# Attention, MoE and MLP on one core: GpSimd's low part of q starts after both casts, and ScalarE copies the sink strips

### What is the reference?

```python
# attention: B, H, S, D = 2, 8, 768, 64; n_sink = 4; window = 128
scores = scale * np.matmul(q, k.transpose(0, 1, 3, 2))
keep = (pos[None, :] < n_sink) | ((rel >= 0) & (rel < window))
scores = np.where(keep, scores, -1e9)
a = np.exp(scores - np.max(scores, axis=-1, keepdims=True))
a = a / (np.sum(a, axis=-1, keepdims=True) + 1e-09)
attn = np.matmul(a, v)
# MoE: x (1536, 512), 8 experts, w1 (8, 512, 1024), w2 (8, 1024, 512)
expert_idx = np.argmax(logits, axis=1)
out[mask] = gate_w[mask, None] * (np.maximum(x[mask] @ w1[e], 0.0) @ w2[e])
# MLP: w_in (512, 2048), w_out (2048, 512)
h = x @ w_in
return np.maximum(0.01 * h, h) @ w_out
```

### Which lines change?

GpSimd waits for both casts of a head (q's and k's) before it subtracts q's low part; k's follows as before. The copy of the sink strips is made by ScalarE, behind the exponential of the next head's first tile, where VectorE made it behind the mask of that tile.

```diff
             def split_low(h):
                 s = h % 2
                 pool.drain()
-                pool.wait_ge(hi_done, 2 * h + 1)
+                pool.wait_ge(hi_done, 2 * h + 2)
                 pool.tensor_tensor(q_st[s][D:P, :], q_raw[s][D:P, :], q_st[s][D:P, :].bitcast(F32),
                                    ALU.subtract).then_inc(lo_done, 1)
                 pool.drain()
-                pool.wait_ge(hi_done, 2 * h + 2)
                 pool.tensor_tensor(k_lo[s][:, :], k_raw[s][:, :], k_hi[s][:, :].bitcast(F32),
                                    ALU.subtract).then_inc(lo_done, 1)
...
+            def sinks_gathered(h):
+
+                act.wait_ge(exp_done, (h + 1) * QT)
+                if h > 0:
+                    act.wait_ge(tr_done, 3 * h)
+                act.activation(p_sink[:, :, :], p_head[h % 2][:, 2:QT, P:KW], ACT.Copy).then_inc(sinks_done, 1)
...
                     if t + 2 < TILES:
                         exp_tile(*divmod(t + 2, QT))
+                    if i == 4:
+                        sinks_gathered(h)
                     if i in (2, 4, 5):
                         copy_group(3 * h + (2, 4, 5).index(i))
...
-            def sinks_gathered(h):
-
-                dve.wait_ge(exp_done, (h + 1) * QT)
-                if h > 0:
-                    dve.wait_ge(tr_done, 3 * h)
-                dve.tensor_copy(p_sink[:, :, :], p_head[h % 2][:, 2:QT, P:KW]).then_inc(sinks_done, 1)
...
                         mask_tile(h, i)
-                        if i == 0 and h > 0:
-                            sinks_gathered(h - 1)
                         if i == 2 and h > 1:
                             normed_head(h - 2)
...
-                sinks_gathered(NH - 1)
```

### What does the profiler show before the change?

One profiled execution on the slowest core, in us unless ns is written; L12 is line 12 of the kernel. 1 busy time (PEld: TensorE's weight loads), 2 busy tenths in 40 slices (PEclk: granted clock), 3 DMA queues, 4 the chain that ended last, 5 costly groups with the idle time before them and its releaser, 6 DMA issues.

```text
span 705.0 us, 10356 instructions
## 1 busy us (share of the span) xinstructions
PE 618.7 (88%) x3122; PEld 513.4 (73%) x3123; DVE 349.5 (50%) x730; ACT 288.1 (41%) x556; POOL 211.2 (30%) x248
## 2 busy tenths in 40 slices
PE   0878968877559999999999948999999999999996
PEld 0767857766447887887787736888878888788885
DVE  4867858692729425485926454333342222322222
ACT  0555645544128335466726433333242222322222
POOL 5866756541027424365635440000000000000000
PEclk9999989888569999999999977999999999999999
DMA  8698876716318713573934446000030000100001
GB/s 190 186 272 179 176 188 156 196 41 105 83 31 288 255 54 110 203 277 133 354 123 159 160 136 251 1 1 0 1 106 14 0 0 0 60 0 0 0 0 60
DMA packets 39936, 80.12 MB, mean 114 GB/s; under 512 B 5272, under 2 KB 15512, under 8 KB 39392
## 3 DMA queue, kind: packets, MB, share of 16 engines
q1 hardware_dynamic: 37104, 70.55, 34.5%
q0 software_dynamic: 2800, 9.19, 3.9%
HBM read 68.71 MB, written 11.02 MB: 113 GB/s over the span
## 4 chain that ended last, share of the span: by engine, by line
PE 44%; issue 19%; DVE 9%; POOL 9%; POOLq 7%; DMA 6%; ACT 3%; DVEq 2%; SPq 1%; ACTq 0%
PE bank L923 13%; PE bank L924 13%; PE bank L925 13%; DMA k_raw<-in_kT 5%; POOL x_blk L467 2%; DVE k_hi L1037 2%; POOLq L481 2%; POOL loB L513 2%; POOL loA L513 2%; PE bank L753 1%; POOL k_lo L412 1%; POOLq L489 1%; PE bank L725 1%; DVE s_m L1110 1%; PE bank L981 1%
## 5 line engine op out<-in xcount | busy, mean ns | idle before, releaser
L1474 DVE TENSOR_TENSOR g_sb<-g_sb,bank 128x512 f32<-128x512 f32 x48 | 33.0, 687 | 144.4 <-ACT g_sb L681 144.4
L681 ACT ACTIVATE g_sb<-bank 128x512 f32<-128x512 f32 x48 | 28.7, 598 | 149.1 <-PE bank L925 149.1
L923 PE MATMUL bank<-yT_hi,hiA 128*128 128x512 f32 x192 | 75.6, 394 | 1.5 <-DVE yT_lo L1465 1.5
L923 PE MATMUL bank<-hiB,gT_hi 128*128 128x512 f32 x192 | 75.3, 392 | 0.5 <-DVE gT_lo L1476 0.3
L924 PE MATMUL bank<-yT_lo,hiA 128*128 128x512 f32 x192 | 75.4, 393 | 0.0
L925 PE MATMUL bank<-yT_hi,loA 128*128 128x512 f32 x192 | 75.2, 392 | 0.0
L924 PE MATMUL bank<-loB,gT_hi 128*128 128x512 f32 x192 | 74.7, 389 | 0.0
L925 PE MATMUL bank<-hiB,gT_lo 128*128 128x512 f32 x192 | 74.7, 389 | 0.0
L567 ACT ACTIVATE p_head<-s_m,nmax 128x288 f32<-128x288 f32 (+1 forms) x96 | 47.2, 505 | 63.0 <-DVE nmax L1110 62.6
L1414 DVE TENSOR_TENSOR loB<-raw,hiB 128x512 fp32r<-128x512 f32 x64 | 55.0, 895 | 24.9 <-ACT hiB L612 24.6
L725 PE MATMUL bank<-ident,p_head 128*128 128x128 f32 x176 | 41.9, 315 | 23.2 <-ACT p_head L567 21.6
(11 more groups left out here) (227 smaller groups left out, 1366.3 us busy)
## 6 DMA issues: line engine op xcount, KB each, us to landing
raw<-in_w SPq DMA_DIRECT2D x32, 1024.0 KB, 6.3
k_raw<-in_kT SPq DMA_DIRECT2D x32, 224.0 KB, 4.8
q_raw<-in_qT SPq DMA_DIRECT2D x32, 192.0 KB, 4.4
raw<-in_w_in SPq DMA_DIRECT2D x4, 1024.0 KB, 4.9
raw<-in_w_out SPq DMA_DIRECT2D x4, 1024.0 KB, 9.0
v_sb<-in_v SPq DMA_DIRECT2D x16, 192.0 KB, 3.0
x_tokens<-x_pair SPq DMA_DIRECT2D x8, 384.0 KB, 7.1
y_in<-y_tokens SPq DMA_DIRECT2D x12, 256.0 KB, 4.0
```

Source lines behind the costliest of these rows:

```text
L923: pe.matmul(ps, lhs_hi, rhs_hi, start=first_, stop=False)
L1474: dve.tensor_tensor(g_sb[f % 2][:, :], g_sb[f % 2][:, :], g_ps[f % 2][:, :], ALU.max).then_inc(leaky_done, 1)
```

### How fast was the old version?

| | us |
|---|---|
| median of 3 runs | 712.55 |
| lowest, highest | 711.53, 716.58 |
| the profiled execution's own time | 706.73 |
| its span | 705.0 |
| mean granted clock of TensorE | 0.947 |
| busy PE, DVE, ACT, POOL | 618.7, 349.5, 288.1, 211.2 |

### Faster or slower?

Faster: a run takes 0.7% less time than it did.

| | before | after |
|---|---|---|
| median, us (20 runs each) | 712.11 | 706.83 |
| lowest to highest, us | 706.83 to 716.78 | 701.90 to 711.93 |
| profiled execution, us | 706.73 | 701.90 |
| span, us | 705.0 | 700.2 |
| mean granted clock of TensorE | 0.947 | 0.954 |

The ratio of the times is 0.993, 95% interval 0.9904 to 0.9957: 3 to 7 us less. VectorE lost 19.3 us of busy time, the program about 5 us.

A forecast was written before the change was run, and what follows sets the result against it. In the attention stage no engine was taken as full; loads pace two stretches. Five k_hi pieces (6 us) and strips (1 us) off, eight heads of 0.5 us (4 us) on: some 3 us off 712.55, 709.5 us, range 701 to 717.

The forecast's parts named there:

- The size of the cast's saving: VectorE's k cast beside GpSimd's q subtraction: 2.00 to some 0.65 us, 1.3 less in 15 later casts, 20 us in all.
- GpSimd's later pair: GpSimd's two low parts start later: k_lo ends 5.6 us after the q cast's start instead of 5.10, 0.5 later.
- What that costs: GpSimd's later pair on the chain: eight heads lose 0.5 us each, 4 us together.
- The k casts on the chain: About five k_hi pieces on the attention stage's chain, each worth 1.3 us, 6 us off in sum.
- The loads take back some of any gain: Waits for loads in the attention stage (11.34 us at 86.60) take back some of any gain; no size given.
- The strips: Strip copy moves from VectorE (0.23 us median, 0.62 where it meets loA) to idle ScalarE: 1 us off.
- The way to the slower side: GpSimd's late pair delays scores and casts in nearly all 16 heads, 0.5 us each: 719 us; no chance of its own.

### Why was the prediction right?

The prediction was 709.5 us, range 701 to 717, for 712.55, a gain of 3 us. Measured: 706.83 against 712.11, ratio 0.993 (0.9904 to 0.9957), a gain of 5.3 us, 3.1 to 6.8 by the interval. Direction and range held, and what happens to the cast of k was described rightly. Which part of the saved time reaches the end was not: the terms of the sum were placed almost wholly where a load covers them, gains and losses alike, and the largest part of the measured gain lies in a place that the sum did not name. That the total came out near is in part luck.

**The main cause.** GpSimd's subtraction on q starts one VectorE operation later, behind the cast of k, and what stood behind it on VectorE is free: in all heads but three the cast of k (0.62 us in the median of 16 instead of 2.01), and in head 15 in_place, a small operation of the routing (0.28 us instead of 1.84). With only the wait changed the kernel took 0.9939 of the time before (0.9914 to 0.9965), with the wait in heads 10 to 15 alone 0.9956 (0.992 to 0.9991), with the wait in heads 0 to 9 alone 1.0014 (0.9984 to 1.0045). The traces say where it counts. In us, one execution of each kernel, from the start of one head's q cast to that of another, and from head 15's to the row that ends the routing:

| kernel | head 10 to 13 | head 14 to 15 | head 15 to the end of the routing |
|---|---|---|---|
| before | 26.42 | 10.41 | 47.56 |
| wait in heads 0 to 9 alone | 26.38 | 10.41 | 47.95 |
| wait in heads 10 to 15 alone | 25.46 | 10.68 | 44.90 |
| wait in all heads | 25.06 | 10.67 | 44.50 |
| strips alone | 25.44 | 9.73 | 45.82 |
| both, the changed kernel | 23.34 | 9.98 | 44.34 |

Left out is the stretch from head 13 to head 14: it ends in a wait for head 14's load in all six kernels, 2.08 to 7.59 us, so what was gained in the first column is covered by it. Behind that wait the changed kernel gained 3.7 us, of 4.7 by which its routing ended sooner, and 3.2 of them lie behind head 15's q cast. From that cast to the next operation that fills x_pair (an earlier head's result), a stretch in which in_place was freed, it was 4.78 us instead of 6.60; the other 1.4 us, up to the end of the routing, are not traced to rows.

**The size of the cast's saving**, 2.0 to some 0.65 us for fifteen casts, 20 us of VectorE: the single cast right, the sum somewhat large. The sixteen casts took 27.0 us before and 10.7 after, 16.3 less, since three had not been held at all and some others only in part. VectorE's busy time fell from 349.5 to 330.2 us, but 7.1 us of that are the strip copies, which left it. The reason given was right: before, the q subtraction ended at 100.42 us (98.61 + 1.81) and the k cast 0.48 us later, though it had begun at 98.90. The cast stood still until GpSimd was done and then ran. The Trainium skill, page "SBUF — State Buffer", section "SBUF: two separate sides", says of the port pair that the two engines share that whoever starts first holds it for the whole instruction while "the other fully blocks"; the two rows agree.

**GpSimd's later pair**, k_lo 5.6 us after the start of the q cast instead of 5.1: right, 5.71 us. **What that costs**, 0.5 us in each of eight heads, 4 us together: too large. With the wait in heads 0 to 9 alone, where the casts gain and the pair comes later, the sum of both was 1.0 us of loss (0.0014 x 713.68), and its interval allows 3.2 at most. In the changed trace GpSimd does stand on the chain in most of the heads up to 8, and head 8's q cast starts at 77.1 us instead of 76.3, behind a wait of 1.29 us for its load that the kernel before did not have. But the q cast of head 10 waits for a load, 6.30 us before and 6.46 after, and starts at the same time in both. A delay in a stretch that ends in such a wait is covered by it.

**The k casts on the chain**, five at 1.3 us, 6 us: too large, for the same reason. The wait that covers the delay swallows the saving, and the chain of the kernel before has four k casts of more than 1 us that do not go on to k_lo, at 62, 99, 115 and 137 us. Only the last lies behind head 14's load. There the cast became 1.4 us shorter, but the sum left out what the later subtractions would meet instead: three small operations of the routing took 3.80 us where they had taken 1.86, and with the wait alone this head took 0.26 us longer than before. What made the wait worth 4.3 us all the same (3.1 in the late heads alone) is, by the traces, mostly head 15, where the cast had been 0.62 us all along.

**The loads take back some of any gain**: right. By this pair of traces head 14 could have begun 3.9 us sooner and began 1.0 us sooner; its wait grew from 2.08 to 4.92 us. The size is uncertain, for that wait differs between executions: it was 5.30 us with the wait in heads 0 to 9 alone, where the heads from 10 on are as before. With the weight piece ahead of it in the queue cut to an eighth the wait fell to 0.55 us and the ratio to the kernel before was 0.9884 (0.9837 to 0.993).

**The strips**, 1 us: small if they are moved alone, which brought 2.7 us (0.9962, 0.9939 to 0.9985). In the kernel before, the sixteen copies took 7.1 us of VectorE, 0.23 in the median and up to 1.26 beside GpSimd. Beside the wait what they add is not measurable. In the traces the two edits add up between the q casts of heads 14 and 15 (0.26 us lost by the wait, 0.68 gained by the strips, 0.43 gained by both), but not behind head 15's (3.06 and 1.74, 3.22 with both).

**The way to the slower side**, GpSimd's pair holding up nearly all 16 heads, 719 us (719.6 by its own terms, 712.55 + 8 - 1): did not happen. In the odd head where half a microsecond of loss was expected, q cast to q cast took 6.45 us and not 7.77; with the wait alone it took 7.13. Making q's low part only half as long, 0.8 us off GpSimd in each head of the changed kernel, made VectorE ready for head 10 only 0.6 us sooner; the ratio of that kernel to the one before was 0.9898, its interval 0.9856 to 0.9939 too wide to give the remaining cost of GpSimd's pair in the late heads. That stays open, as does why the two edits do not add behind head 15.

### What carries over to other kernels?

When a copy or cast on VectorE takes three times what its size asks, look at what GpSimd does in the same microseconds: starting GpSimd's operation behind the cast can make the cast three times shorter (0.62 us instead of 2.00 here) and the later result only some 0.6 us later. Then look at what the moved operation meets instead: here it met three small operations, which gave the whole gain of one head back. Then cut the stage at the places where an engine waits for a load. What is gained or lost between two such places is swallowed by the next wait; only what is gained behind the last one reaches the end in full.

### What did the runs show of the hardware?

Operations of 6 and 12 columns are blocked as well, and the blocking goes both ways. In the changed kernel three operations of the routing took 1.37, 1.35 and 1.08 us beside GpSimd (6 columns, 6 and 12); later, with GpSimd idle, the same three took 0.17 us each. In the kernel before, where GpSimd's pair ended sooner, they had taken 0.54, 1.15 and 0.17. This addition of 6 columns took 0.17 us before:

```profile
127.78 0.94 DVE L1146 TENSOR_TENSOR ss<-ss,ss_pair 128x6 f32<-128x6 f32 x1
```

The other way round, GpSimd's loA at 104.88 us took 1.60 us instead of 1.28 (its median): the q cast, which had waited for GpSimd's squares, was ahead of it and ran until 105.34. The mask operation, with one of its operands in PSUM, was 0.45 us beside GpSimd as well as without it, and no strip copy on ScalarE took over 0.305 us, in the changed kernel or with the strips alone.
